# Opening of an attention and expert kernel: first products by terms over two tiles, x split ahead of three weight pieces

## The edit

ScalarE's program stays as it is. GpSimd makes the low part of w_in piece 0 alone instead of pieces 0 and 1. VectorE splits x first and then makes the w_in pieces 1, 2 and 3 instead of 2 and 3. On TensorE six matmuls whose result nobody reads come behind the last output of the attention; then the first two tiles of h are made together, term by term: high x high for both, high w_in x low x for both, low w_in x high x for both. The third tile follows by `mm1`, and the waits for the copied x and the last state now come behind all three tiles.

```diff
--- before.py
+++ after.py
@@ -530,21 +530,35 @@
                     pe.wait_ge(x1_hi_ready, opened(at(g, GC, GC)))
                 if not (opening and f < 2):
                     pe.wait_ge(act_done, opened(at(g, FT, f - 1)))
-                if opening and f % (FT // 2) == 0:
-                    pe.wait_ge(win_hi_done, WCH // 2 if f == 0 else WCH)
-                fs = slice(f * P, (f + 1) * P)
+                if opening and f == FT // 2:
+                    pe.wait_ge(win_hi_done, WCH)
                 for n, (wt, xt) in enumerate(((win_hi, x1_hi), (win_lo, x1_hi), (win_hi, x1_lo))):
-                    if n == 1 and opening and f == 0:
-                        pe.wait_ge(win_lo_pool, 2)
-                        pe.wait_ge(win_lo_dve, 2)
                     if n == 1 and opening and f == FT // 2:
-                        pe.wait_ge(win_lo_dve, WCH - 2)
+                        pe.wait_ge(win_lo_dve, WCH - 1)
                     if n == 2 and f == 0:
                         pe.wait_ge(x1_lo_ready, opened(at(g, GC, GC)))
-                    for kk in range(KT):
-                        t = nc.tensor.matmul(bank_h[f % 2][:], wt[:, kk, fs], xt[:, kk, :],
-                                             start=(n == 0 and kk == 0), stop=(n == 2 and kk == KT - 1))
+                    t = mm1_term(f, n, wt, xt)
                 t.then_inc(h_ready, 1)
+
+            def mm1_term(f, n, wt, xt):
+                for kk in range(KT):
+                    t = nc.tensor.matmul(bank_h[f % 2][:], wt[:, kk, f * P:(f + 1) * P], xt[:, kk, :],
+                                         start=(n == 0 and kk == 0), stop=(n == 2 and kk == KT - 1))
+                return t
+
+            def mm1_first_two():
+
+                pe.wait_ge(win_hi_done, WCH // 2)
+                pe.wait_ge(x1_hi_ready, opened(GC))
+                for f in range(2):
+                    mm1_term(f, 0, win_hi, x1_hi)
+                pe.wait_ge(x1_lo_ready, opened(GC))
+                for f in range(2):
+                    mm1_term(f, 1, win_hi, x1_lo)
+                pe.wait_ge(win_lo_pool, 1)
+                pe.wait_ge(win_lo_dve, WCH // 2 - 1)
+                for f in range(2):
+                    mm1_term(f, 2, win_lo, x1_hi).then_inc(h_ready, 1)
 
             def mm2(g, f):
                 pe.wait_ge(g_hi_ready, opened(at(g, FT, f + 1)))
@@ -600,10 +614,13 @@
             for piece, c in ((scores, 1), (output, 0), (scores, 2), (output, 1), (scores, 3), (output, 2),
                              (output, 3)):
                 piece(0, c)
+            for _ in range(6):
+                nc.tensor.matmul(bank_a[1][:, 0:P], C("causal"), C("causal"), start=True, stop=True)
+            mm1_first_two()
+            for f in range(2, LAG):
+                mm1(0, f)
             pe.wait_ge(x1_copied, opened(GC))
             pe.wait_ge(state_ready, opened(GC))
-            for f in range(LAG):
-                mm1(0, f)
 
             def group(g, first=False, last=False):
                 router = None if first else (transpose_x2, router_logits)
@@ -954,8 +971,7 @@
             for c in range(GC):
                 scale_chunk(0, c)
             pool.wait_ge(state_ready, opened(GC - 1))
-            for i in range(2):
-                split_win_low(pool, i, win_lo_pool)
+            split_win_low(pool, 0, win_lo_pool)
             for f in range(LAG - 1):
                 denominator(0, f)
                 numerator(0, f)
@@ -1139,9 +1155,9 @@
             update_state(0, 2)
             copy_x1(0, 2)
             copy_x1(0, 3)
-            split_win_low(dve, 2, win_lo_dve)
-            split_win_low(dve, 3, win_lo_dve)
             split_x1(0)
+            for i in range(1, WCH // 2):
+                split_win_low(dve, i, win_lo_dve)
             update_state(0, 3)
             split_wout_low(dve, 0)
             split_wout_low(dve, 1)
```

## What the kernel has to compute

```python
# 1: per head, state and output of a token
state = gamma * state + outer(k[t], v[t])
y[t] = scale * q[t] @ state
# x: 3072 tokens x 512
# 2: rational activation, w_in 512 x 2048, w_out 2048 x 512
h = x @ w_in
g = (a[0] + a[1]*h + a[2]*h**2 + a[3]*h**3) / (1 + abs(b[0])*abs(h) + abs(b[1])*h**2 + 1e-6)
x = g @ w_out
# 3: the expert of the largest logit, w1 512 x 1024, w2 1024 x 512
e = argmax(x @ w_gate + modality_bias[modality_id])
out = gate * (relu(x @ w1[e]) @ w2[e])
```

## The kernel as it stood

| what | value |
|---|---|
| time, median of 3 runs (lowest to highest) | 1080.54 us (1079.82 to 1082.18) |
| time of the profiled execution | 1079.92 us |
| its span | 1078.0 us |
| TensorE busy in the span | 1036.5 us (96%) |
| VectorE busy | 704.7 us (65%) |
| ScalarE busy | 536.6 us (50%) |
| GpSimd busy | 694.1 us (64%) |
| TensorE busy and granted clock, 15.0 to 21.5 us | 6.50 us, 1.00 |
| 21.5 to 30.6 us | 0.00 us, 0.75 |
| 30.6 to 36.0 us | 5.40 us, 0.50 |
| 36.0 to 45.0 us | 8.65 us, 0.99 |
| 52.0 to 62.6 us | 6.80 us, 1.00 |
| 62.6 to 68.0 us | 5.39 us, 0.68 |
| 68.0 to 100.0 us | 32.00 us, 1.00 |

### One profiled run, no edit

One profiled execution on the slowest core, in us unless ns is written; L12 is line 12 of the kernel. 1 busy time (PEld: TensorE's weight loads), 2 busy tenths in 40 slices (PEclk: granted clock), 3 DMA queues, 4 the chain that ended last, 5 costly groups with the idle time before them and its releaser, 6 DMA issues.

```text
span 1078.0 us, 19503 instructions
## 1 busy us (share of the span) xinstructions
PE 1036.5 (96%) x5958; PEld 847.6 (79%) x5959; DVE 704.7 (65%) x741; ACT 536.6 (50%) x850; POOL 694.1 (64%) x505
## 2 busy tenths in 40 slices
PE   7889999999999999999999999789999999999995
PEld 5667878888888888888888887668888888888884
DVE  6799987788878887888788875652433424344221
ACT  3666575557555755575557666142433414334211
POOL 3599889878987898789878999243424334244111
PEclk9899999999999999999999999689999999999998
DMA  8511111121111111111101005244505143350100
GB/s 333 201 40 45 74 40 40 42 77 40 39 42 75 39 39 44 72 39 39 45 33 39 1 1 195 85 147 154 196 23 195 43 181 104 128 195 29 40 28 17
DMA packets 29816, 87.18 MB, mean 81 GB/s; under 512 B 4300, under 2 KB 4428, under 8 KB 27216
## 3 DMA queue, kind: packets, MB, share of 16 engines
q1 hardware_dynamic: 21152, 67.77, 17.5%
q0 software_dynamic: 4880, 12.59, 3.4%
q10 hardware_dynamic: 3744, 6.33, 1.6%
HBM read 76.19 MB, written 13.89 MB: 84 GB/s over the span
## 4 chain that ended last, share of the span: by engine, by line
PE 90%; DVE 3%; ACT 2%; POOL 1%; DMA 1%; issue 1%; SPq 0%; ACTq 0%; DVEq 0%; POOLq 0%
PE bank L545 23%; PE bank L555 16%; PE bank L688 15%; PE bank L710 15%; PE bank L559 8%; PE bank L697 2%; PE bank L483 2%; PE bank L514 2%; PE bank L584 1%; PE bank L672 1%; PE bank L522 1%; PE bank L510 1%; DMA win_raw<-in_moe_w_in 1%; DVE work L1088 1%; PE bank L574 1%
## 5 line engine op out<-in xcount | busy, mean ns | idle before, releaser
L1088 DVE RECIPROCAL work<-work 128x256 f32<-128x256 f32 x192 | 328.5, 1731 | 47.1 <-POOL work L939 47.0
L939 POOL TENSOR_TENSOR work<-work 128x512 f32<-128x512 f32 x96 | 143.5, 1495 | 59.4 <-ACT work L768 59.2
L555 PE MATMUL bank<-wout_hi,g_hi 128*128 128x512 f32 x384 | 156.5, 407 | 1.0 <-issue 1.0
L999 POOL DMA_INDIRECT out<-e_y_sb,slot_token x29 | 29.6, 1019 | 193.3 <-ACT e_y_sb L891 192.2
L555 PE MATMUL bank<-wout_lo,g_hi 128*128 128x512 f32 x384 | 151.1, 394 | 0.0
L951 POOL TENSOR_TENSOR g_lo<-work,g_hi 128x512 fp32r<-128x512 f32 x96 | 128.7, 1340 | 17.9 <-ACT g_hi L783 17.9
L944 POOL TENSOR_TENSOR work<-work 128x512 f32<-128x512 f32 x96 | 131.7, 1372 | 8.8 <-ACT work L776 7.7
L947 POOL TENSOR_TENSOR work<-work 128x512 f32<-128x512 f32 x96 | 131.0, 1365 | 7.5
L783 ACT CAST g_hi<-work 128x512 fp32r<-128x512 f32 x96 | 60.0, 625 | 152.0 <-DVE work L1098 152.0
L688 PE MATMUL bank<-w_parts,x_hi 128*128 x464 | 123.7, 399 | 2.9 <-DVE x_lo L1277 2.9
L710 PE MATMUL bank<-w_parts,h_hi 128*128 x464 | 118.2, 397 | 2.1 <-DVE h_lo L1284 2.1
(11 more groups left out here) (146 smaller groups left out, 1711.0 us busy)
## 6 DMA issues: line engine op xcount, KB each, us to landing
raw<-in_moe_w SPq DMA_DIRECT2D x16, 2048.0 KB, 8.5
att<-in_heads SPq DMA_DIRECT2D x20, 1024.0 KB, 4.8
x_scratch<-tile_rows ACTq DMA_DIRECT2D x24, 256.0 KB, 2.3
win_raw<-in_moe_w_in SPq DMA_DIRECT2D x8, 512.0 KB, 12.4
wout_raw<-in_moe_w_out SPq DMA_DIRECT2D x8, 512.0 KB, 14.9
first_att<-in_heads SPq DMA_DIRECT2D x6, 512.0 KB, 9.4
att<-in_heads SPq DMA_DIRECT2D x2, 512.0 KB, 5.6
rows<-x_scratch,slot_token POOLq DMA_INDIRECT x32, 3.4
```

What stands on the lines that cost most here:

```text
L555: nc.tensor.matmul(acc[c][:], g_hi[:, f % 2, c * P:(c + 1) * P], wt[:, f, :], start=(f == 0 and n == 0), stop=False)
L939: nc.gpsimd.tensor_tensor(h_den[:, s], h_den[:, s], h_q2[:, s], ALU.add).then_inc(den_ready, 1)
L1088: nc.vector.reciprocal(den, den).then_inc(recip_done, 1)
```

## On the chip

The kernel needs nearly the same time, 0.24% less.

The kernel after the change takes 1075.57 us (median of 17 runs, 1074.28 to 1077.87). The kernel before, run again beside it, takes 1078.24 us (17 runs), so the three runs from which 1080.54 us came were on the high side. The ratio is 0.9976 with a 95% interval of 0.9968 to 0.9984: faster by 2.6 us (1.7 to 3.5). That is about half of the 4.9 us that was forecast; the forecast time of 1075.7 us agrees with the measured one only by luck, because the median of before came down by 2.3 us.

What follows compares the result with a forecast made beforehand. TensorE was taken to bound the kernel from about 68 us; tile 0, 6.3 us earlier, would bring the first reciprocal from 39.28 to 34.4 us and pass on 4.9 us: 1075.7 us, range 1073.8 to 1079.0.

Steps and rivals of the forecast that it cites:

- TensorE is bound from 68 us on: From about 68 us to the end TensorE bounds the kernel, so only shorter TensorE pauses in the opening save time.
- The first terms run at full clock from 24.5 us: Opening products on TensorE: x high parts complete at 24.45 us, first term ends 26.3, second 28.2, w_in pieces done 28.8.
- The fillers cost nothing: Unread matmuls behind the opening's attention: about 1.4 us of TensorE work, lying in its pause at no cost.
- Tile 0 is finished 6.3 us earlier: Opening: third term of tile 0 ends near 29.8 us instead of 36.07; VectorE's first reciprocal at 34.4 us against 39.28.
- From the first reciprocal on the chain moves as a whole: Reciprocals, mask and the 3.81 us pause ahead of the next group's output matmuls all move by 4.9 us.
- The way to the other side: Half clock after opening pauses of 1.5, 0.5, 2.2 us: 2 us won; second fall: nothing, 1080.8 us; chance within 0.2%: 0.16.

## Review

### Why the prediction came out half right

The main cause of the gain is that VectorE starts its first reciprocal 4.0 us earlier: TensorE no longer waits for the last state update before its first products, the low parts of x are ready when it needs them, and these products run at full clock. VectorE's wait ahead of that reciprocal fell from 4.24 to 1.16 us, the first reciprocal from 39.28 to 35.26 us and the mask that ends TensorE's second pause (ahead of the next group's output matmuls) from 61.28 to 57.45 us. Of these 3.8 us 1.1 went back behind the pause, where TensorE worked at half clock for 5.9 us instead of 3.4 us. What is left, 2.75 us at the next group's second chunk, agrees with the measured 2.6 us (ratio 0.9976, 1.7 to 3.5 us). The forecast was 4.9 us, 1080.54 to 1075.7 us. That 1075.57 us was measured is luck: the median of before came down to 1078.24 us.

- *TensorE is bound from 68 us on, so only its pauses in the opening count.* Right: the traces hold the distance from the second to the fourth chunk (40.1 us in both).
- *The first terms run at full clock from 24.5 us, the low parts of x are ready in time, the third term waits until 28.8 us.* Right: 24.51 us, no wait at the second term, and 28.85 us. The three w_in pieces took 3.48 us together, without GpSimd beside them.
- *The fillers cost nothing.* The trace agrees: they lie in the pause, which still had 1.40 us left. What the clock would have done without them was not tried.
- *Tile 0 is finished 6.3 us earlier, and VectorE starts its first reciprocal at 34.4 us.* The first half was right, the second too early by 0.9 us, and this is the first step that failed. VectorE was free at 34.10 us, but its input, GpSimd's first add, ended at 35.22 us. The forecast left ScalarE and GpSimd, through which tile 0 reaches VectorE, out of the sum. ScalarE took tile 0 at 31.38 us, not at 29.9 us, because it had four weight pieces to round first. In the trace before, the first of these pieces started at 24.75 us, and all four were done at 29.65 us, just in time; in all eight later traces it started between 26.2 and 26.6 us. The old kernel had 6.4 us of slack there and could not show it. GpSimd's add then took 1.99 us instead of 1.28 us, beside VectorE's last w_in piece, and that is most of the 0.9 us: at 1.28 us it would have ended near 34.5 us. With the last of ScalarE's pieces put behind tile 0, ScalarE took tile 0 at 30.16 us and VectorE's wait went, but the add still ran beside VectorE's split, which took 2.30 us for 1.22 us, and only 0.3 us were won. ScalarE's pieces are thus the smaller part.
- *From the first reciprocal on the chain moves as a whole, the second pause with it.* This is the second step that failed, and the larger one. VectorE's part moved as a whole (4.0 us at the reciprocal, 3.8 us at the mask), but the pause did not leave the clock where it was. Before, TensorE restarted at full clock at 62.6 us and fell to half near 63.5 us (0.75 granted from 63 to 64 us); after, with the pause from 55.4 to 58.8 us, the clock had fallen near 57.8 us (0.90 from 57 to 58 us), and the restart was at half. With the pause filled by a second computation of one tile, the stretch from the mask to the second chunk is 22.9 us in both kernels, for 24.4 us before and 25.5 us after; the kernel after gains 2.8 us in time from the fill (ratio to before 0.9950 for 0.9976) and the kernel before 1.0 us (0.9991, not clear of nothing). The 1.1 us are thus read from one trace of each kernel; the times agree, but their difference of 1.8 us has an interval from -0.3 to 4.0 us. With that fill in both, the change is worth 4.4 us in time (2.5 to 6.4) and 3.4 us at the mask in the traces, so the forecast of 4.9 us lies within the interval but above the traces.
- *The way to the other side: the clock still falls in the new short pauses and nothing is left.* The clock did fall in one of them. It was forecast at 2.2 us and was 3.63 us, since ScalarE took tile 0 late, and tile 2 took 5.5 us instead of 2.8 us. But the three terms of tile 0 ran at full clock, and the chain waited for tile 2 by little: with this pause filled by small matmuls the stretch from the first reciprocal to the mask fell by 0.3 us, and the time by nothing that can be measured.

Neither half of the change shows a gain alone. With the order of VectorE's and GpSimd's splits alone the time ratio was 0.9996 (0.9986 to 1.0006) and the mask came 1.05 us earlier; with TensorE's order alone it was 0.9994 (0.9981 to 1.0007) and 1.74 us, since the second term then waited 3.26 us for the low parts of x and the clock fell. Together they moved the mask by 3.9 us, counted from the end of the attention.

What stays open is why the clock fell at another point of the pause. The page "TensorE: Matmul & The Clock Gate" of the Trainium skill says in its section "What's actually happening" that one kernel has a different number of slow matmuls from run to run, depending on the clock gate's phase at the start of the kernel. The page says so of the clock's rise; if it held for the fall as well, the 1.1 us would be a matter of chance for each execution. The phase itself was not varied, and no run here shows it. Two things bear on it. The same loss stands in all three traces in which this pause was still near 3.8 us (24.4 us from the mask to the second chunk before, and with either half of the change alone), and only the one with 3.34 us lost more. But executions of one kernel do differ in the clock: of the twelve with TensorE's order alone, the three fastest took 1075.5 to 1075.6 us at a mean granted clock of 0.984 to 0.985, and the four slowest 1080.3 to 1081.6 us at 0.979.

### What to carry to other kernels

- Follow a gain on through every engine that stands between the wait removed and the next one, and look for work that had slack in the old kernel: here ScalarE had 6.4 us of it before and none after, and GpSimd's first add, which had run alone, came to lie beside VectorE's splits.
- When a wait of TensorE moves, price the work behind it at both clock levels. A pause of 3.8 us cost 1.6 us before and one of 3.3 us cost 2.6 us after, and the difference was over a quarter of what had reached the pause; a tile computed twice in the pause got both back in the traces.
- Two halves of a reordering may each be worth nothing measurable and together 2.6 us. Here each left a wait that the other removes, and the mask moved by 1.05 and 1.74 us alone and by 3.9 us together.

### What the runs showed of the hardware

- The restart clock depends on more than the length of the pause. After pauses of 3.3 to 4.1 us TensorE restarted at half clock (3.34 and 3.63 us in the kernel after; 4.05 us ahead of tile 2 in the run that computed a tile twice later on), or at full clock and the clock fell soon behind (3.81 us in the kernel before). With small matmuls in the pause ahead of tile 2, TensorE later paused for 2.26 and for 2.17 us in one execution: behind the first the clock fell within 1 us of the restart (0.50 granted from 45 to 48 us, restart at 43.94 us), behind the second it stayed full.
- Redundant products can make a kernel faster: 12 more products of 512 columns, 2.7 us of TensorE's time in a pause, took 2.8 us (1.2 to 4.4) off the kernel after.
- A w_in piece (128 x 1024, float32, two inputs) took VectorE 1.22 us alone, and 2.30 and 3.37 us beside a GpSimd instruction; GpSimd's own piece took 2.37 us ahead of VectorE's splits, and 3.33 us beside one. The extra time looks like waiting for the other's instruction: VectorE's piece of 3.37 us ended at 27.24 us, 1.1 us after GpSimd's piece (26.16 us), and GpSimd's add of 1.99 us ended 1.1 us after VectorE's (35.22 and 34.09 us). That is near the time that each takes undisturbed (1.22 and 1.28 us).
